# Dense-layer product tiles taken two to a PSUM bank in a three-layer kernel

**Profile.** The page is one execution under the profiler, slowest core; times in us unless marked ns, Lnnn a source line. Parts: engine busy times, 40 slices in busy tenths (PEclk is TensorE's granted clock), DMA queues, the critical chain, the costliest instruction groups (busy, mean ns, idle before and its releaser), DMA issues.

```text
span 2176.7 us, 58693 instructions
## 1 busy us (share of the span) xinstructions
PE 2111.4 (97%) x25270; PEld 1600.7 (74%) x25270; DVE 1585.1 (73%) x3323; ACT 1004.5 (46%) x1894; POOL 702.6 (32%) x639
## 2 busy tenths in 40 slices
PE   4799999999999999999999999999999999999999
PEld 3688888888888776677776667777666777666776
DVE  7987787878775367777777777777777777777666
ACT  4666666666665444333344433334433334443333
POOL 5144434444422423243322321332332232232112
PEclk9899999999999999999999999999999999999999
DMA  4211111111000200000000000000000000000000
GB/s 126 61 25 21 24 21 24 24 25 25 17 17 2 88 2 30 1 30 30 1 30 30 1 30 30 1 1 30 30 1 30 30 1 30 30 1 1 30 30 30
DMA packets 92834, 54.21 MB, mean 25 GB/s; under 512 B 75776, under 2 KB 89088, under 8 KB 92192
## 3 DMA queue, kind: packets, MB, share of 16 engines
q1 hardware_dynamic: 88672, 43.95, 7.3%
q10 hardware_dynamic: 3904, 6.50, 0.9%
HBM read 45.72 MB, written 4.72 MB: 23 GB/s over the span
## 4 chain that ended last, share of the span: by engine, by line
PE 83%; DVE 7%; POOL 4%; ACT 3%; issue 3%; DVEq 0%; POOLq 0%
PE pC L819 17%; PE pM L809 16%; PE pA L819 9%; PE pM L732 8%; PE pZ L809 8%; PE pP L809 8%; PE pM L718 5%; PE pX L819 4%; PE pP L540 2%; PE pC L512 1%; POOL norm L944 1%; PE pX L563 1%; PE pZ L567 1%; POOL mid L965 1%; DVE a L1390 1%
## 5 line engine op out<-in xcount | busy, mean ns | idle before, releaser
L1039 POOL TENSOR_TENSOR mid<-s,mid 128x1024 f16<-128x1024 f32 x144 | 306.3, 2127 | 972.0 <-ACT mid L1284 972.0
L819 PE MATMUL pC<-wop,mid 128*128 128x192 f16 x4608 | 396.5, 246 | 0.0
L809 PE MATMUL pM<-x,wop 128*128 128x512 f16 x1728 | 388.6, 379 | 0.0
L819 PEld LDWEIGHTS pC<-wop,mid 128*128 128x128 f16 x4608 | 381.8, 98 | 0.0
L809 PEld LDWEIGHTS pM<-x,wop 128*128 128x128 f16 x1728 | 169.0, 98 | 203.6
L1273 ACT ACTIVATE h<-pP 128x512 f32<-128x512 f32 x96 | 57.3, 597 | 500.1 <-PE pP L809 500.1
L1284 ACT ACTIVATE mid<-s 128x1024 f16<-128x1024 f32 x192 | 203.0, 1057 | 141.9 <-DVE s L1689 140.4
L965 POOL TENSOR_TENSOR mid<-g,mid 128x256 f16<-128x256 f32 x192 | 155.1, 812 | 250.1 <-ACT mid L1167 249.2
L718 PE MATMUL pM<-x,mid 128*128 128x256 f16 x1728 | 206.9, 274 | 6.0 <-DVE g L1497 5.9
L819 PE MATMUL pA<-wop,mid 128*128 128x192 f16 x2304 | 205.8, 246 | 2.0 <-DVE mid L1667 2.0
L819 PEld LDWEIGHTS pA<-wop,mid 128*128 128x128 f16 x2304 | 192.0, 98 | 14.4 <-DVE mid L1667 4.0
(11 more groups left out here) (234 smaller groups left out, 3589.2 us busy)
## 6 DMA issues: line engine op xcount, KB each, us to landing
stage<-in_moe_w SPq DMA_DIRECT2D x15, 1536.0 KB, 6.6
x<-in_q SPq DMA_DIRECT2D x24, 192.0 KB, 2.7
v_in<-in_v SPq DMA_DIRECT2D x24, 192.0 KB, 2.7
out<-mid SPq DMA_DIRECT2D x12, 384.0 KB, 2.4
k_in<-in_k SPq DMA_DIRECT2D x23, 192.0 KB, 3.6
x<-in_moe_w_in ACTq DMA_DIRECT2D x1, 3072.0 KB, 11.5
x<-in_moe_w_out ACTq DMA_DIRECT2D x1, 3072.0 KB, 12.9
wop<-in_moe_w SPq DMA_DIRECT2D x1, 1536.0 KB, 10.3
```

Of the source, the lines that this page charges most:

```text
L809: ins = pe.matmul(dst[:, :], a, b, start=kd == 0 and m_ == 0, stop=kd == KD - 1 and m_ == 2)
L819: ins = pe.matmul(bank_[:, i * DH:(i + 1) * DH], a, b, start=start and i == 0 and j == js[0] and m_ == 0, stop=stop and i == 1 and j == js ...
L1039: nc.gpsimd.tensor_tensor(aop[:, 1, S1:, j, :], s32[:, g % 2, :, :], aop[:, 0, S1:, j, :], ALU.subtract).then_inc(s_s_lo, 1)
```

**Timings so far.**

| stretch of the span | PE busy | DVE busy | ACT busy | POOL busy |
|---|---|---|---|---|
| 0 to 150 us (start, first dense parts) | 102.55 | 127.41 | 83.75 | 57.20 |
| 150 to 400 us (attention and dense) | 246.10 | 196.66 | 157.09 | 93.36 |
| 400 to 700 us (attention and dense) | 295.23 | 223.56 | 186.20 | 109.50 |
| 700 to 760 us (last dense part) | 57.12 | 23.62 | 24.42 | 23.77 |
| 760 to 2176 us (experts) | 1410.36 | 1013.88 | 553.00 | 418.75 |

**Computes.**

```python
# attention: B=4, H=8, S=768, D=48, one state per head
k_n = k / (norm(k) + 1e-6)
y[t] = q[t] @ state
state += beta[t] * outer(k_n[t], v[t] - state^T k_n[t])
# dense layer: 3072 tokens, 384 -> 2048 -> 384
h = x @ w_in
g = h * sigmoid(h)
x = g @ w_out
# experts: P = exp(x @ w_gate), normalised 8 times over rows and columns
out = sum_e P[:, e] * (relu(x @ w1[e]) @ w2[e])
```

**Patch.** Two neighbouring tiles of the first product now share a bank, as its left and right 256 columns, and are treated as a pair: PE waits for a free bank once in a pair and signals once in a pair, and one sigmoid, one product with it, one high half and one low half each take 512 columns. The ring g32 goes from four buffers of 256 columns to two of 512. A pair is processed in the slot that holds its second tile, which makes 1, 1, 1, 1, 1, 1 and 2 pairs in the seven slots. The two calls around ACT's and DVE's other work in a slot now divide the slot's pairs rather than its tiles: the first pair stands ahead of that work, and only the last slot has another behind it.

```diff
--- before.py
+++ after.py
@@ -41,7 +41,8 @@
     TM = UB * C
     NMB = T // TM
     SLOTS = LEV + 1
-    GR = 4
+    FP = FT1 // 2
+    GR = 2
     STEPS2 = 3 * FT1
     SUB = TB // 128
     NT = T // 128
@@ -143,8 +144,8 @@
             beta_rows = a32[0:B * H, :, :].rearrange("p h t -> p (h t)")[:, 0:S]
 
             x1 = ab("x1", [128, 2, 2, KD, TM], F16)
-            sig = ab("sig", [128, 2, TM], F32)
-            g32 = ab("g32", [128, GR, TM], F32)
+            sig = ab("sig", [128, 2, 2 * TM], F32)
+            g32 = ab("g32", [128, GR, 2 * TM], F32)
 
 
             scratch = x1[:, 1].rearrange("p a k t -> p (a k t)")[:, 0:(LEV + 3) * C]
@@ -343,6 +344,10 @@
         def tiles(gap):
             return range(FT1 * gap // SLOTS, FT1 * (gap + 1) // SLOTS)
 
+        def pairs(gap):
+
+            return [f // 2 for f in tiles(gap) if f % 2]
+
         def steps(gap):
             return range(STEPS2 * gap // SLOTS, STEPS2 * (gap + 1) // SLOTS)
 
@@ -705,26 +710,29 @@
                 n = part.n
                 if not part.second:
                     for f in tiles(gap):
+                        pair, col = divmod(f, 2)
                         if f == 0:
                             pe.wait_ge(s_m1_lo, 2 * LEV)
                             pe.wait_ge(s_x1lo, (n + 1) * UB)
-                        if f < 2:
-                            pe.wait_ge(s_x2lo_ready, n * KD + f + 1)
-                        pe.wait_ge(s_g32_ready, n * FT1 + f + 1)
+                        if f in (0, 2):
+                            pe.wait_ge(s_x2lo_ready, n * KD + pair + 1)
+                        if col == 0:
+                            pe.wait_ge(s_g32_ready, n * FP + pair + 1)
                         for kd in range(KD):
                             x = [x1[:, part.slot, a, kd, :] for a in range(2)]
                             w = [win[a][:, kd, f * 128:(f + 1) * 128] for a in range(2)]
                             for i, (a, m) in enumerate(passes(*w, *x)):
-                                ins = pe.matmul(pM[(f + part.slot) % 2][:, 0:TM], a, m, start=kd == 0 and i == 0,
-                                                stop=kd == KD - 1 and i == 2)
-                        ins.then_inc(s_l1_done, 1)
+                                ins = pe.matmul(pM[(pair + part.slot) % 2][:, col * TM:(col + 1) * TM], a, m,
+                                                start=kd == 0 and i == 0, stop=kd == KD - 1 and i == 2)
+                        if col:
+                            ins.then_inc(s_l1_done, 1)
                 else:
                     for step in steps(gap):
                         m_, f = divmod(step, FT1)
                         if m_ < 2 and f == 0:
-                            pe.wait_ge(s_g32_ready, (n + 1) * FT1 + m_ + 1)
+                            pe.wait_ge(s_g32_ready, (n + 1) * FP + m_ + 1)
                         if m_ == 0:
-                            pe.wait_ge(s_glo_ready, n * FT1 + f + GR + 1)
+                            pe.wait_ge(s_glo_ready, n * FP + f // 2 + GR + 1)
                         if m_ == 2 and f == 0:
                             pe.wait_ge(s_x2lo_ready, n * KD + 3)
                         w = [wout[a][:, f, m_ * 128:(m_ + 1) * 128] for a in range(2)]
@@ -960,21 +968,22 @@
                 link(nc.gpsimd.tensor_tensor(norm[:, 5, :], norm[:, 4, :], norm[:, 1, :], ALU.add))
                 link(nc.gpsimd.tensor_scalar(norm[:, 6, :], norm[:, 5, :], 0.5, 1e-6, ALU.mult, ALU.add))
 
-            def low_g(part, f):
-                pool.wait_ge(s_ghi_ready, part.n * FT1 + f + 1)
-                nc.gpsimd.tensor_tensor(g_lo[:, f, :], g32[:, f % GR, :], g_hi[:, f, :],
-                                        ALU.subtract).then_inc(s_glo_ready, 1)
+            def low_g(part, pair):
+                pool.wait_ge(s_ghi_ready, part.n * FP + pair + 1)
+                two = slice(2 * pair, 2 * pair + 2)
+                nc.gpsimd.tensor_tensor(g_lo[:, two, :], g32[:, pair % GR, :].rearrange("p (f t) -> p f t", f=2),
+                                        g_hi[:, two, :], ALU.subtract).then_inc(s_glo_ready, 1)
 
             def mlp(part, s):
 
                 if part is None:
                     return
                 if not part.second:
-                    for f in tiles(s):
-                        if f:
-                            low_g(part, f - 1)
+                    for pair in pairs(s):
+                        if pair:
+                            low_g(part, pair - 1)
                 elif s == 0:
-                    low_g(part, FT1 - 1)
+                    low_g(part, FP - 1)
 
             def weight_sums(e, j):
                 pool.wait_ge(s_w2_in, 16 * (e + 1))
@@ -1162,23 +1171,25 @@
                                      pA[:, 0:KD * 128].rearrange("p (k t) -> p k t", k=KD),
                                      ACT.Copy).then_inc(s_x1hi, 1)
 
-            def high_g(part, f):
-                act.wait_ge(s_g32_ready, part.n * FT1 + f + 3)
-                nc.scalar.activation(g_hi[:, f, :], g32[:, f % GR, :], ACT.Copy).then_inc(s_ghi_ready, 1)
+            def high_g(part, pair):
+                act.wait_ge(s_g32_ready, part.n * FP + pair + 3)
+                nc.scalar.activation(g_hi[:, 2 * pair:2 * pair + 2, :],
+                                     g32[:, pair % GR, :].rearrange("p (f t) -> p f t", f=2),
+                                     ACT.Copy).then_inc(s_ghi_ready, 1)
 
             def mlp(part, s, which):
                 if part is None:
                     return
                 n = part.n
                 if not part.second:
-                    for f in tiles(s)[which]:
-                        act.wait_ge(s_l1_done, n * FT1 + f + 1)
-                        nc.scalar.activation(sig[:, f % 2, :], pM[(f + part.slot) % 2][:, 0:TM], ACT.Sigmoid,
+                    for pair in pairs(s)[which]:
+                        act.wait_ge(s_l1_done, n * FP + pair + 1)
+                        nc.scalar.activation(sig[:, pair % 2, :], pM[(pair + part.slot) % 2][:, :], ACT.Sigmoid,
                                              scale=1.0 / (SA * SWI)).then_inc(s_sig_ready, 1)
-                        if f:
-                            high_g(part, f - 1)
+                        if pair:
+                            high_g(part, pair - 1)
                 elif s == 0 and which.start == 0:
-                    high_g(part, FT1 - 1)
+                    high_g(part, FP - 1)
 
             def high_outputs(part, s):
 
@@ -1491,11 +1502,11 @@
 
                 if part is None or part.second:
                     return
-                for f in tiles(s)[which]:
-                    dve.wait_ge(s_sig_ready, part.n * FT1 + f + 1)
-                    dve.wait_ge(s_glo_ready, part.n * FT1 + f + 1)
-                    nc.vector.scalar_tensor_tensor(out=g32[:, f % GR, :], in0=pM[(f + part.slot) % 2][:, 0:TM],
-                                                   scalar=SG / (SA * SWI), in1=sig[:, f % 2, :],
+                for pair in pairs(s)[which]:
+                    dve.wait_ge(s_sig_ready, part.n * FP + pair + 1)
+                    dve.wait_ge(s_glo_ready, part.n * FP + pair + 1)
+                    nc.vector.scalar_tensor_tensor(out=g32[:, pair % GR, :], in0=pM[(pair + part.slot) % 2][:, :],
+                                                   scalar=SG / (SA * SWI), in1=sig[:, pair % 2, :],
                                                    op0=ALU.mult, op1=ALU.mult).then_inc(s_g32_ready, 1)
 
             def low_outputs(part, s):
```

**After the run.** Change in run time: +0.33%.

With the pairs the kernel takes 2186.39 us (median of 7 runs, 2185.3 to 2186.8) against 2179.07 us before; the ratio is 1.0033, with a 95% interval of 1.0024 to 1.0043. The profiled execution has a span of 2183.9 us against 2176.7 us.

The account below looks back on a forecast made before the run. PE was taken to bound the attention-and-dense stretch, busy over 98%, so only its waits could be won: 13 us of g waits minus 6 to 7 given back, about 6.5 us off 2179.07, so 2172 us, range 2162 to 2182.

Parts of the forecast that it names:

- the waits for g go: First product's weight loads on PE: nearly all of their 13.2 us of waiting for g would vanish.
- half of the gain back: PE, arriving earlier, would wait longer for ql (8.2 us before), returning 6 to 7 of 13 us.
- the fourth slot's g comes ahead of the reciprocal: On DVE, g products would no longer stand behind the fourth slot's reciprocal, which is held 1.32 us waiting for GpSimd.
- DVE gets lighter: DVE's g products, merged to 512 columns: about 0.1 us less per pair, 10 us over 96 pairs, little on the path.
- The strongest way to the other side: DVE's attention masks about 1 us late in twelve periods: 12 us against 6, about 2185 us; slower by over 0.2%: 0.19.

**Why the prediction was wrong.**

The prediction was 2172 us, a gain of 6.5 us; measured was a loss of 7.3 us.

**The main cause.** In a period with a first product the change makes DVE's results come later, and PE loses more to them than it wins at g: 9.1 us against 6.0 us over eight periods that run alike. Most of all PE ends up waiting for ql, DVE's low half of the attention's q, and the change makes ql 0.67 us later. The chain runs from GpSimd's kb (k times beta) and power (of the norms of k) over DVE's reciprocal, its masks and ad (the diagonal blocks of an attention matrix) to ql. In pairs, GpSimd's low half of g falls due for two tiles at once, as one operation of 1.16 us in place of two of 0.67 us, just ahead of kb and the power and again beside ad. DVE operations with two SBUF inputs and GpSimd's operations hold each other up: the power starts 0.83 us later against its slot, and ad takes 1.71 us where it took 1.27 us (0.84 us undisturbed). PE's wait for ql from 150 to 700 us rose from 5.7 to 11.1 us. Moving kb and the power ahead of that low half, and nothing else, brought the changed kernel to 2177.38 us; holding the other low half until ad was written, and nothing else, to 2178.12 us; both to 2169.73 us, with 0.5 us of waiting for ql left.

The same two moves also took 12.5 us from the kernel before, so they do more than undo the loss. That the loss comes from there is shown by the difference of the two kernels: in each of those eight periods it was 0.5 us without the moves and 0.07 us with them.

**That the waits for g go: right, but all of it was given back.** Weight loads waited 13.2 us for g, and the prediction took that as time to be won. The waits did go, from 8.3 us to none from 150 to 700 us. PE runs the same instructions in the same order in both kernels, and over the eight periods it came 6.0 us earlier to the first product. But in the fifth slot it then had to wait for three results of DVE, which was late behind the same reciprocal: a (a masked attention matrix), IP (a masked product) and the state. That took 4.7 us back. With 4.4 us lost at ql and 1.0 us at a mask early in the period that follows, this makes the net loss of 4.0 us, to 0.1 us. With kb and the power moved ahead of the low half alone, the 4.7 us were not lost, while PE still waited 9.4 us for ql. With both moves in the kernel before, tile by tile, 4.6 us of waits for g remained, and it ran at 2166.04 us, 3.7 us faster than the pairs with the same moves.

**The step that failed.** The prediction gave half of the gain back to a longer wait for ql, as if ql came at an unchanged time and PE merely reached it earlier. It costed DVE's work and ACT's sigmoid, and never GpSimd's low half, of which the change makes one operation for two tiles (1.16 us for 0.67 us). ql moved by 0.67 us in the period followed here. Over the eight periods PE lost 4.4 us at ql and 4.7 us to DVE's other late results, against the 6.0 us that it won.

**That the fourth slot's g comes ahead of the reciprocal: right, and it helped.** It won 0.6 us back on DVE between the reciprocal and ad. With the halves of g alone in pairs, where the g products of single tiles still stand behind the reciprocal, the kernel took 2195.41 us.

**That DVE gets lighter: right in size, without effect.** The products fell from 78.6 to 66.2 us of work, 12.4 us for 10 expected; ad and al (the low half of that matrix) together grew by 9.6 us from 150 to 700 us (18.8 to 23.0 and 24.6 to 30.0).

**The strongest way to the other side: near in time by luck, wrong in mechanism.** It gave 2185 us, from attention masks held back in the first three slots while DVE waits for a second tile. In those slots of the periods compared PE lost less than 0.1 us. DVE's idle time ahead of the product grew by 8.5 us, from 56.1 to 64.6 us, but that does not show as a shift of PE there. PE's weight loads waited 3.2 us for an attention mask, IP (0.3 us before); that cost PE 0.13 us a period, not there but early in the second-product period that follows.

**What stays open.** Of the loss, 4.0 us lie in the eight periods, and the rest at the start and at the end: PE was 1.5 us late by 162 us and lost 1.4 us more from 619 to 651 us. There, 3 us of difference remained with both moves, and no run isolates what causes it. A part of it is seen, not tested: in the last dense part PE waits 2.5 us for the last pair's low half, which stands behind the experts' weight sums on GpSimd. In the changed kernel alone PE had won 1.9 us at the first product just before, so that part cost little. With both moves the granted clock fell to 0.50 behind that wait, and PE lost 1.7 us more. So the 3.7 us between pairs and tiles with both moves are not all a price of the pairs' order.

**What to carry to other kernels.**

A wait that a profile shows ahead of an engine is worth only what the next waits leave of it: look at which wait ends last in the stage, and follow it to its source before counting the first one as gain. When operations are merged, cost the merge on every engine that takes part, the idle ones above all, and ask what stands behind the longer operation in program order and what else runs beside it. Here moving one small item ahead in GpSimd's order and holding another back was worth 12.5 us to the kernel before, more than any part of the merge.

**What the runs showed of the hardware.**

DVE operations with two SBUF inputs and GpSimd operations took turns: the two ad operations took 0.84 us with GpSimd's low half held until behind them, 1.27 us beside two low halves of 256 columns and 1.71 us beside one of 512. A DVE operation with one operand in PSUM (IP) took 0.68 us beside kb. A plain copy of 128 x 384 float32 elements on DVE took 1.32 us beside a low half and 0.35 us elsewhere.

GpSimd's low half took 0.67 us for 256 columns and 1.16 us for 512, undisturbed, which is less than twice as long. The power of a tile of just 128 x 16 elements took 2.92 us, more than any other GpSimd operation in these periods.

In the changed kernel with both orders, the granted clock was 0.50 (the level of 1.2 GHz) from 736 to 738 us, behind the 2.54 us wait of PE in the last part. Behind a wait of the same length it fell to 0.50 with either order alone as well. The changed kernel alone, with such a wait there too, kept 1.00 from 700 to 768 us.
